# Retention attention feeding a mixture of experts: whole-row loads in a ring of four, 64x64 state products, logits summed in PSUM

## What was changed

Each tile is loaded as one transfer of 8 KB rows (tile 0 still as two) into a ring of four slots; the fourth slot lies where the last piece of `w1` goes, so that piece is loaded after the ring has used it. A slot is reloaded after its tile's state sum (or its last product). The natural-order keys of the sixth tile of each batch, which nothing reads, are now loaded too. The product with the state becomes 8 matmuls of 64x64 blocks, one for each head, in groups of four that lie in four different quarters of the array, and the state has no zero blocks. This puts the heads of `ps_y` in another order, which the transposes, `phi` and `acc` follow. The slot logits are four matmuls summed in PSUM, straight into token order, with no copy and second product. The softmax steps of a batch are placed one tile earlier. The slot inputs go to a 128x256 accumulator. Each pair of experts waits for its own part of `w1`.

```diff
-        ring = at("ring", [3, QKV], MISC)
+        ring = [at(f"ring_{i}", [QKV], o) for i, o in enumerate((base + 7 * SLOT + 8192, MISC, MISC + 8192, MISC + 16384))]
...
-        state = at("state", [PAIRS, P], MISC + 51200)
+        state = at("state", [PAIRS, DH], MISC + 51200)
...
-        W2_PIECED = {(0, 0), (0, 1), (1, 1), (2, 0), (3, 0)}
+        W2_PIECED = {(1, 1), (2, 0)}
...
-        ps_y, ps_state, ps_x = heads(3), heads(4), bank[:, 5, :]
-        ps_lt, ps_l, ps_slin = bank[:, 6, 0:P], bank[:, 6, P:P + SLOTS], bank[:, 2, :]
...
+        ps_y = bank[:, 2:4, 0:2 * P].rearrange("p j (i t) -> p j i t", i=2)
+        ps_state, ps_x = bank[:, 4, 0:PAIRS * DH].rearrange("p (h d) -> p h d", h=PAIRS), bank[:, 5, :]
+        ps_l, ps_max, ps_row = bank[:, 6, 0:SLOTS], bank[:, 7, 0:P], bank[:, 7, P:P + SLOTS]
+        ps_total, ps_slin = bank[:, 6, 64:65], bank[:, 7, 2 * P:4 * P]
...
+        def y_head(i, c, j):
+
+            return 2 * c + i, ps_y[64 * c:64 * c + 64, j, i, :]
...
             def load_w1(i):
                 e, k = i // 2, 2 * (i % 2)
-                sp.dma_start(w1a[:, e, k:k + 2], w1[e][:, k:k + 2]).then_inc(w1_in, 16)
-
-            def load_qk(g):
-
-                if g > 2:
-                    b, c = divmod(g - 3, CH)
-                    if c == 0:
-                        sp.wait_ge(scores_ready, 2 * (g - 3) + 2)
-                    else:
-                        sp.wait_ge(qd_ready, 5 * b + c)
-                sp.dma_start(ring[:, g % 3, 0:1024], qkv[g][:, 0:1024]).then_inc(qk_in[g % 3], 16)
-
-            def load_kv(g):
-
-                if g > 2:
-                    b, c = divmod(g - 3, CH)
+                sp.dma_start(w1a[:, e, k:k + 2], w1[e][:, k:k + 2]).then_inc(w1_in[e // 2], 16)
+
+            def load(g):
+
+                if g >= RING:
+                    b, c = divmod(g - RING, CH)
                     if c < CH - 1:
                         sp.wait_ge(statesum_done, 5 * b + c + 1)
                     else:
-                        sp.wait_ge(yT_done, g - 2)
-                k = 1024 if g % CH < CH - 1 else 1536
-                sp.dma_start(ring[:, g % 3, k:QKV], qkv[g][:, k:QKV]).then_inc(kv_in[g % 3], 16)
-
-            load_qk(0)
-            load_kv(0)
-            load_qk(1)
-            for g in range(1, TILES):
-                if g + 1 < TILES:
-                    load_qk(g + 1)
-                load_kv(g)
-                if g == 1:
-                    sp.dma_start(qtab[:], qtab_d).then_inc(qtab_in, 16)
-                    sp.dma_start(phis[:], phi).then_inc(phi_in, 16)
-                if g > 2:
-                    for i in range((g - 3) * 16 // 21, (g - 2) * 16 // 21):
-                        load_w1(i)
-
-
+                        sp.wait_ge(yT_done, g - RING + 1)
+                sp.dma_start(ring[g % RING][:], qkv[g]).then_inc(qkv_in[g % RING], 16)
+
+            sp.dma_start(ring[0][:, 0:1024], qkv[0][:, 0:1024]).then_inc(qkv_in[0], 16)
+            sp.dma_start(ring[0][:, 1024:QKV], qkv[0][:, 1024:QKV]).then_inc(kv0_in, 16)
+            load(1)
+            sp.dma_start(qtab[:], qtab_d).then_inc(qtab_in, 16)
+            for j in range(2):
+                for c in range(2):
+                    sp.dma_start(phis[64 * c:64 * c + 64, 2 * j:2 * j + 2, :],
+                                 phi[64 * j:64 * j + 64, 2 * c:2 * c + 2, :]).then_inc(phi_in, 16)
+            load(2)
+            load(3)
+            for g in range(RING, TILES):
+                load(g)
+                for i in range((g - 4) * 15 // 20, (g - 3) * 15 // 20):
+                    load_w1(i)
+            sp.wait_ge(statesum_done, 5 * B - 2)
+            load_w1(15)
...
-            sp.wait_ge(qd_ready, 5 * B - 2)
-            load_piece(0, 0, 0)
-            sp.wait_ge(qd_ready, 5 * B - 1)
-            load_piece(0, 1, 0)
             sp.wait_ge(statesum_done, 5 * B - 1)
-            load_piece(0, 0, 1)
-            sp.wait_ge(qd_ready, 5 * B)
-            load_piece(3, 0, 0)
+            load_w2(0, 0)
+            sp.wait_ge(statesum_done, 5 * B)
+            load_w2(0, 1)
+            load_piece(1, 1, 0)
             sp.wait_ge(probs_ready, 2 * TILES)
             load_piece(2, 0, 1)
-            sp.wait_ge(statesum_done, 5 * B)
-            load_piece(0, 1, 1)
-            load_piece(1, 1, 0)
             sp.wait_ge(yT_done, TILES)
-            load_piece(3, 0, 1)
+            load_w2(3, 0)
             load_piece(1, 1, 1)
             load_w2(1, 0)
-            sp.wait_ge(lt_done, TILES)
+            sp.wait_ge(l_done, TILES)
             sp.wait_ge(xpose_done, TILES)
             load_piece(2, 0, 0)
             sp.wait_ge(slin_done, B)
...
             def scale_queries(g):
                 qT = unit(g)[0]
-                pool.wait_ge(scores_ready, 2 * g + 2)
+                pool.wait_ge(qkv_in[g % RING], 16 * (g // RING) + 16)
...
                 pe.wait_ge(xT_stored, g)
-                pe.wait_ge(state_stored, 10 * b + 2 * c)
+                pe.wait_ge(state_stored, 5 * b + c)
                 pe.wait_ge(qd_ready, 5 * b + c)
-                for p in range(PAIRS):
-                    pe.matmul(ps_y[:, p, :], state[:, p, :], qd[:, g % 2, p, :], start=(p == 0), stop=False,
+                for i, c, j in product(range(2), repeat=3):
+                    p, to = y_head(i, c, j)
+                    r = slice(64 * j, 64 * j + 64)
+                    pe.matmul(to, state[r, p, :], qd[r, g % 2, p, :], start=(i == 0), stop=False,
                               skip_group_check=True)
 
             def y_from_chunk(g):
                 c = g % CH
                 v = unit(g)[3]
-                pe.wait_ge(kv_in[g % 3], 16 * (g // 3) + 16)
+                if g == 0:
+                    pe.wait_ge(kv0_in, 16)
                 pe.wait_ge(probs_ready, 2 * g + 2)
                 if c == 0 and g > 0:
                     pe.wait_ge(xT_stored, g)
-                for p in range(PAIRS):
-                    for j in range(2):
-                        h = 2 * p + j
-                        last = pe.matmul(ps_y[64 * j:64 * j + 64, p, :], v[:, 64 * h:64 * h + 64],
-                                         probs[:, g % 2, j, p, :], start=(c == 0 and p == 0), stop=(p == PAIRS - 1),
-                                         skip_group_check=True)
+                for i, j, half in product(range(2), repeat=3):
+                    p, to = y_head(i, half, j)
+                    h = 2 * p + j
+                    last = pe.matmul(to, v[:, 64 * h:64 * h + 64], probs[:, g % 2, j, p, :],
+                                     start=(c == 0 and i == 0), stop=(i == 1), skip_group_check=True)
                 last.then_inc(yT_done, 1)
...
-                        last = pe.matmul(ps_state[r, p, r], kd[:, (5 * b + c) % 2, at_h], v[:, at_h],
+                        last = pe.matmul(ps_state[r, p, :], kd[:, (5 * b + c) % 2, at_h], v[:, at_h],
...
-                    last = pe.transpose(ps_x[:, P * k:P * k + P], xT[:, g % 2, k, :], ident)
+                    two = ps_x.rearrange("p (c i j d) -> p i j c d", c=2, i=2, j=2)[:, k % 2, k // 2]
+                    last = pe.transpose(two, xT[:, g % 2, k, :], ident)
                 last.then_inc(xpose_done, 1)
 
-            def logits_parts(g):
-                pe.wait_ge(xT_stored, g + 1)
+            def slot_logits(g):
                 if g > 0:
-                    pe.wait_ge(lt_stored, g)
                     pe.wait_ge(l_stored, g)
                 for k in range(KT):
-                    last = pe.matmul(ps_lt[32 * k:32 * k + 32, :], phis[:, k, :], xT[:, g % 2, k, :],
-                                     start=True, stop=True)
-                last.then_inc(lt_done, 1)
-
-            def logits_sum(g):
-                pe.wait_ge(lt_stored, g + 1)
-                pe.matmul(ps_l, lt4[:], i4, start=True, stop=True).then_inc(l_done, 1)
+                    last = pe.matmul(ps_l, xT[:, g % 2, k, :], phis[:, k, :], start=(k == 0), stop=(k == KT - 1))
+                last.then_inc(l_done, 1)
...
@@ -527,68 +515,56 @@
                 last = g == TILES - 1
                 if not last:
                     scores(g + 1)
-                if b > 0 and c == 2:
-                    max_transpose(b - 1)
-                if b > 0 and c == 3:
-                    max_row(b - 1)
-                if b > 0 and c == 4:
-                    x_transpose(g - 2)
                 if c > 0:
                     y_from_state(g)
                 if g == 1:
                     pe.wait_ge(small_in, 16)
-                    pe.wait_ge(phi_in, 16)
-                if g > 0 and not (b > 0 and c == 3):
+                    pe.wait_ge(phi_in, 64)
+                if g > 0:
                     x_transpose(g - 1)
-                if g > 1:
-                    logits_sum(g - 2)
-                if last:
-                    logits_parts(g - 1)
+                    slot_logits(g - 1)
+                if b > 0 and c == 1:
+                    max_transpose(b - 1)
```

(136 more changed lines are left out.)

## The program it belongs to

```python
def _attn_ref(q, k, v):                    # q, k, v: (4, 8, 768, 64)
    for t in range(S):
        state = gamma * state + einsum('bhd,bhe->bhde', k[:, :, t], v[:, :, t])
        y[:, :, t] = scale * einsum('bhd,bhde->bhe', q[:, :, t], state)

def _moe_ref(x, phi, w1, w2):              # x: (3072, 512), 8 experts, 4 slots each
    logits = x @ phi
    d = softmax(logits, axis=0)            # exp(l - max) / (sum + 1e-9)
    slot_input = d.T @ x
    for e in range(E):
        slot_out[e] = maximum(slot_input[e] @ w1[e], 0.0) @ w2[e]   # 512 -> 1024 -> 512
    c = softmax(logits, axis=1)
    return c @ slot_out

def _moe2_ref(x, w_in, w_out):             # 512 -> 2048 -> 512
    h = x @ w_in
    return (h * (1.0 / (1.0 + exp(-1.702 * h)))) @ w_out
```

## Baseline

| | |
|---|---|
| median of 3 runs | 456.32 us (455.84 to 456.7) |
| profiled execution: its own time | 456.82 us |
| profiled execution: span | 454.6 us |
| PE busy | 438.3 us (96%) |
| DVE, ACT, POOL busy | 242.2, 216.3, 198.3 us |
| HBM read, written | 67.16 MB, 6.29 MB |
| moved by DMA in each fortieth of the span (11.4 us), GB/s | 304 310 404 400 415 393 408 408 332 416 355 314 407 419 402 251, then 0 to 49 |

### Its profile

The page is one execution under the profiler, slowest core; times in us unless marked ns, Lnnn a source line. Parts: engine busy times, 40 slices in busy tenths (PEclk is TensorE's granted clock), DMA queues, the critical chain, the costliest instruction groups (busy, mean ns, idle before and its releaser), DMA issues.

```text
span 454.6 us, 10022 instructions
## 1 busy us (share of the span) xinstructions
PE 438.3 (96%) x4102; PEld 382.6 (84%) x4102; DVE 242.2 (53%) x453; ACT 216.3 (48%) x423; POOL 198.3 (44%) x268
## 2 busy tenths in 40 slices
PE   6999999999899988899999999999999999999996
PEld 5898889888753345588888999999999999999995
DVE  1454737556272024567665646474746464746463
ACT  1324343333313066566655655666555656565651
POOL 2535425254010000000001977777777777686860
PEclk9999999999999998999999999999999999999999
DMA  8999999999989996001010101010101010101011
GB/s 304 310 404 400 415 393 408 408 332 416 355 314 407 419 402 251 0 1 46 1 47 0 48 1 48 1 46 1 49 1 48 0 48 1 48 0 48 2 48 46
DMA packets 18044, 74.09 MB, mean 163 GB/s; under 512 B 2000, under 2 KB 2256, under 8 KB 14032
## 3 DMA queue, kind: packets, MB, share of 16 engines
q1 hardware_dynamic: 17712, 72.69, 41.0%
q10 hardware_dynamic: 288, 0.77, 0.5%
HBM read 67.16 MB, written 6.29 MB: 162 GB/s over the span
## 4 chain that ended last, share of the span: by engine, by line
PE 93%; ACT 2%; DMA 2%; DVE 1%; issue 1%; POOL 0%; SPq 0%; DVEq 0%; POOLq 0%
PE bank L739 40%; PE bank L712 14%; PE bank L450 5%; PE bank L475 5%; PE bank L686 5%; PE bank L462 4%; PE bank L613 3%; PE bank L643 3%; PE bank L500 3%; PE bank L491 2%; PE bank L509 2%; DMA ring<-in_qkv_dram 2%; PE bank L578 1%; PE bank L520 1%; PE bank L671 1%
## 5 line engine op out<-in xcount | busy, mean ns | idle before, releaser
L888 ACT ACTIVATE z<-bank 128x512 f32<-128x512 f32 x96 | 57.4, 598 | 100.9 <-PE bank L686 100.9
L431 POOL TENSOR_TENSOR z<-z 128x128 f32<-128x128 f32 x72 | 37.8, 525 | 149.4 <-ACT z L888 148.6
L800 ACT ACTIVATE ghi<-z 128x512 fp32r<-128x512 f32 (+1 forms) x168 | 90.0, 578 | 3.6 <-POOL z L436 2.6
L739 PE MATMUL bank<-wtlo,ghi 128*128 128x256 f32 x288 | 81.5, 283 | 0.0
L739 PE MATMUL bank<-wthi,ghi 128*128 128x256 f32 x288 | 81.5, 283 | 0.0
L739 PE MATMUL bank<-wthi,glo 128*128 128x256 f32 x288 | 81.5, 283 | 0.0
L1147 DVE TENSOR_TENSOR glo<-z,ghi 128x384 fp32r<-128x384 f32 x72 | 42.8, 595 | 70.6 <-POOL z L436 70.6
L433 POOL TENSOR_TENSOR z<-z 128x256 f32<-128x256 f32 x72 | 76.8, 1067 | 5.7
L739 PE MATMUL bank<-whi,ghi 128*128 128x256 f32 x216 | 61.1, 283 | 0.0
L739 PE MATMUL bank<-wlo,ghi 128*128 128x256 f32 x216 | 61.1, 283 | 0.0
L739 PE MATMUL bank<-whi,glo 128*128 128x256 f32 x216 | 61.1, 283 | 0.0
(11 more groups left out here) (128 smaller groups left out, 742.5 us busy)
## 6 DMA issues: line engine op xcount, KB each, us to landing
ring<-in_qkv_dram SPq DMA_DIRECT2D x44, 512.0 KB, 7.4
w1a<-in_w_dram SPq DMA_DIRECT2D x16, 1024.0 KB, 9.3
w<-in_w_dram SPq DMA_DIRECT2D x11, 1024.0 KB, 8.6
out_dram<-ot SPq DMA_DIRECT2D x24, 256.0 KB, 2.0
w<-in_w_dram SPq DMA_DIRECT2D x10, 512.0 KB, 7.4
win<-in_w_in_dram SPq DMA_DIRECT2D x4, 1024.0 KB, 14.5
wraw<-in_w_out_dram SPq DMA_DIRECT2D x8, 512.0 KB, 16.0
ring<-in_qkv_dram SPq DMA_DIRECT2D x4, 256.0 KB, 7.2
```

Source lines behind the costliest of these rows:

```text
L431: nc.gpsimd.tensor_tensor(a[:, 4, :], a[:, 0, :], a[:, 2, :], ALU.add).then_inc(s1_ready, 1)
L739: last = pe.matmul(to, left, right, start=(opens and f == 0 and i == 0), stop=(f == HP - 1 and i == 2), skip_group_check=True)
L800: return nc.scalar.activation(dst, src, ACT.Copy)
L888: nc.scalar.activation(z[n % 4][:, 0:4, :].rearrange("p a t -> p (a t)"), bank[:, 0, :], ACT.Gelu_apprx_sigmoid).then_inc(gated, 1)
```

## Forecast, written ahead of the run

TensorE was taken to bound the attention loop, which would turn to waiting for loads once tiles got shorter. 456.3 - 7.7 (loop) + 1 (w2 loads) gave 449.6 us, predicted as 449.5, range 445.0 to 454.5.

## Measured

Run time went up by 0.58%.

The changed kernel takes 459.17 us (median of 5 runs, 457.2 to 461.88) where the kernel before takes 456.32. The ratio worked out over the runs is 1.0058, with a 95% interval of 1.003 to 1.0085. It is slower by 2.85 us, and the prediction said 449.5.

The account below looks back on a forecast made before the run.

Parts of the forecast that it names:

- the 10.8 us of saving in the loop: Attention loop: 0.54 us saved on the state product in each of 20 tiles, 10.8 us, of which 7.7 are kept.
- TensorE bounds the loop: Attention loop before the change: TensorE busy for all of 20 to 50 us, 4.60 us a tile, DMA almost level.
- The state product in 64x64 blocks takes 0.55 us and saves 0.54: Attention tile: eight 64x64 blocks, four at a time, take about 0.55 us instead of 1.09, saving 0.54.
- The logits come out even, one block of about 0.9 us with the transposes: Attention tile: the gaps of 0.58 and 0.35 us become one block of about 0.9 us.
- The loop then waits for its loads at 405 GB/s: Attention loop: a 4.06 us tile would want 452 GB/s; at 405 the loop ends near 112 us, not 119.7.
- the 4.06 us of the prediction: Attention loop: the shorter tile time, which would want 1.05 MB of its row and 0.79 MB of w1.
- The fourth slot only lets the queue start fuller: Tile ring of the attention loop: the fourth slot only lets the load queue start fuller; no time of its own given.
- The expert weights come through a full queue, 1 us: After the loop: w2 must come earlier through a queue moving 348 to 424 GB/s, for which 1 us is taken off.
- The other side: whole rows leave TensorE waiting in every tile, 458 us: Attention loop: loads issued after the state sum leave the queue at 375 GB/s; 458 us; chance of slower 0.08.

Follow-up runs that it names:

- The one with both put back: The changed kernel with the old slot logits (sum behind the state sum) and tile 1 in two transfers again: 455.31 us, 0.996 of the kernel before.

## Review

### Why the prediction was wrong

The main cause: the change took 0.49 us off the state product of each attention tile and put 0.46 us back onto TensorE in the same tile. The tile went from 4.60 to 4.57 us, so the 10.8 us of saving in the loop that the prediction began with (7.7 of which it kept, for 449.5 us) shrank to nothing. What was left over is a start that is 2 us later: the end of the last product with the values came 2.18 us later than before, and the scores of the fourth tile 2.05 us later. With the old form of the slot logits put back into the changed kernel, and its sum right behind the transposes, the tile took 4.34 us and the kernel 454.7 us (0.995 of the kernel before). With the new logits alone in the kernel before, it took 465.3 us (1.017).

- *TensorE bounds the loop.* Right. It is busy for all of the 30 us from 20 to 50 us in both kernels.
- *The state product in 64x64 blocks takes 0.55 us and saves 0.54.* Nearly right: 0.60, a saving of 0.49. What the step left out is what comes behind it. The transposes took 0.44 us behind the full-width product (with the new logits in the kernel before, too) and 0.59 behind the 64x64 one. The new order in which they write is not the reason: the kernel before, with its plain order, also took 0.59 us for them in the first tile of a batch, where they stand right behind the scores. The net saving was 0.34 us a tile. The Trainium skill, in "TensorEngine Tiling (Array Packing)", section "Key Properties", says that changing the tiling mode drains TensorE. These numbers agree, and so does the sum of the logits: 0.14 us behind the transposes, 0.33 behind the narrow state sum. As far as these traces show, the price is paid where full-width work follows narrower work: the product with the values, whose weights are 128x64, took the same 1.02 us behind the full-width logits as behind the 32-column parts.
- *The logits come out even, one block of about 0.9 us with the transposes.* This is the step that failed. The block took 0.59 + 0.81 = 1.40 us, and 0.31 of the difference are the logits (0.81 for 0.50), 0.15 the transposes. The prediction added up the old gaps and did not ask what the new products do. Each one now loads 128 columns of weights to stream only 32 past them; each has two records in the trace, and the eight records of a tile took 0.81 us, 0.10 each. Streaming little saves little: eight records of the old state product, with 128 columns of weights and 128 streamed, took 0.89 us where they stood behind full-width transposes. The old parts loaded 32 columns and streamed 128, four side by side, 0.36 us for eight records. The weight loads of the logits took 18.5 us between 20 and 110 us, and 9.5 before. The Trainium skill, in "TensorE: Matmul & The Clock Gate", section "LDWEIGHTS (loading the stationary operand)", has the time of a weight load grow with the number of columns. The trace agrees in direction: 108 ns for 32 columns and 192 for 128, where each record overlaps the next.
- *The loop then waits for its loads at 405 GB/s.* Not reached. At 4.57 us a tile the loop asked for no more than before, and moved 380 GB/s from 20 to 50 us. So the loads are not why the changed kernel gained nothing. As a limit the figure was near: with a tile of 4.34 us the queue brought 408 GB/s on average from 20 to 110 us (418 in the best 30 us), and TensorE waited 1.0 us for the ring. No run had the 4.06 us of the prediction.
- *The fourth slot only lets the queue start fuller*, so the start costs nothing. Wrong by 2 us. The second tile as one transfer of 1 MB held the scores until 11.04 us instead of 9.70, and TensorE came out of that wait at half clock. With ten products put into that wait, whose result nothing uses, the clock stayed at 1.00 and the kernel took 457.8 us (1.0012 instead of 1.0058). With the second tile split in two transfers but nothing in the gap, it took 459.9 us: the scores started at 9.49 us, but at half clock.
- *The expert weights come through a full queue, 1 us.* Not seen in the changed kernel's profile. With the second tile split in two transfers TensorE waited 1.2 us there.
- *The other side: whole rows leave TensorE waiting in every tile, 458 us.* Close to the measured time by luck, and not for that reason. The changed kernel's profile has two waits for the ring, 4.8 us in all: 1.33 before the first tile's scores and 3.43 before the second's.

What stays open: how much of the slower executions is spent on waits for `w2` or the ring. One execution of each kernel was profiled, and with the 4.34 us tile they spread from 452.4 to 458.0 us. The 64x64 state product was not run alone in the kernel before, nor were the ring of four slots and the wider slot-input accumulator. That the weight loads are what sets the 0.10 us of a logit record is read from the records; no run separates them from the summing in PSUM.

### What to carry to other kernels

Price a small matmul by both of its operands. Keep the narrow one as the weights and stream the wide one, even if that needs a copy and a second product: 0.50 against 0.81 us in the kernel before, 0.36 + 0.22 against 0.81 in the changed one. Price a change of tile shape with what stands next to it, and put full-width work behind full-width work: the same sum of the logits took 0.33 us behind the narrow state sum and 0.22 behind the transposes of the same kernel. Where the first transfers are merged into larger ones, see what the first product waits for, and what the wait does to the clock.

### What was not expected of the hardware

The change between tile shapes had a price that can be read: 0.15 us for four transposes behind 64x64 products, and 0.19 us more for a sum of two records behind 128x64 products (0.33 for 0.14). The kernel before paid such a price too, at its state product: 1.09 us right behind the scores, whose weights are 64x128, and 0.89 behind full-width transposes:

```profile
56.09 0.89 PE bank L462 x8
```

So part of the 0.49 us saved there only moved on to the next full-width work, the transposes.

The granted clock fell once in most of the profiled executions, either at the start or between 170 and 190 us. The kernel before, the changed one with the gap filled and the kernel before with only the new logits ran the start (0 to 20 us) at 1.00 and were lower later (0.79 and 0.79 from 172 to 180 us, and 0.91 from 180 to 200). The changed one, the one with the second tile split alone and the two with only the old logits were at 0.83 to 0.91 at the start and at 1.00 from 172 to 180 us. The one with both put back had 0.91 and 0.89. Each time the stretch before had idle time on TensorE. But with the split TensorE idled for 2.22 us before the scores at 9.49 us and ran them at half clock, and in the kernel before it idled for 2.19 us there and did not. What decides that, no run here shows.
